# Fp32 values and first scores without splits, contiguous score ring, ten unused matmuls on TensorE

## The edit

Values and probabilities stay in fp32, and weighing is one fp32 matmul where it was three fp32r passes; the same holds for the value sinks. The scores of the first 28 units are one fp32 matmul on unsplit K and Q (the lower 64 rows of Q are zero for those groups) in place of two passes. K goes straight into the band in fp32 and is split for later groups only. VectorE writes the masked scores into a contiguous ring of four, and ScalarE's exponential writes them from there into the strided buffer. The copy of the transposed probabilities is made by VectorE for even units and by ScalarE for odd ones. GpSimd splits the first four weight tiles. TensorE begins with ten matmuls of the identity that nothing reads. Loads are reordered.

```diff
-    EARLY_Q = 3
-    EARLY_W = 2
+    EARLY = LEAD // GROUP
+    EARLY_W = 4
+    P_RING = 3
+    N_RING = 4
...
-        kq_raw = sb("kq_raw", [P, 2, 2, GROUP * P], F32, band)
-        bv_raw = sb("bv_raw", [P, 2, GROUP * D], F32, band)
-        sink_raw = sb("sink_raw", [P, DM], F32, band)
+        q_raw3 = sb("q_raw3", [P, 3, GROUP * P], F32, band)
+        bk_raw = sb("bk_raw", [P, H, BAND], F32, band)
         bkT = sb("bkT", [P, H, BAND], F32R, band)
         bq_hi = sb("bq_hi", [P, 2, GROUP * P], F32R, band)
         bq_lo = sb("bq_lo", [P, 2, GROUP * P], F32R, band)
-        bv = sb("bv", [P, 2, 2, DM], F32R, band)
-        bvs = sb("bvs", [P, 2, DM], F32R, band)
+        bv = sb("bv", [P, 2, DM], F32, band)
+        bvs = sb("bvs", [P, DM], F32, band)
+        bnegs = sb("bnegs", [P, N_RING, BAND], F32, band)
         bprobs = sb("bprobs", [P, 2, BAND, GROUP], F32, band)
-        bpT = sb("bpT", [P, 2, 2, 3 * P], F32R, band)
+        bpT = sb("bpT", [P, P_RING, 3 * P], F32, band)
         band_bias = sb("band_bias", [P, 4, BAND], BF16, band)
...
+            def load_k(k):
+                if EARLY + 2 <= k:
+                    sp.wait_ge(kq_ready, k - EARLY - 1)
+                elif 4 <= k:
+                    sp.wait_ge(u_scored, GROUP * (k - 1))
+                sp.dma_start(bk_raw[:, heads_of(k), own_cols(k)], k_pack[k]).then_inc(k_loaded[k % 4], 16)
+            def load_q(k):
+                if EARLY + 3 <= k:
+                    sp.wait_ge(kq_ready, k - EARLY - 2)
+                elif 3 <= k:
+                    sp.wait_ge(u_scored, GROUP * (k - 2))
+                sp.dma_start(q_raw3[:, k % 3, :], q_pack[k]).then_inc(q_loaded[k % 3], 16)
             def load_v(k):
...
+                if 4 <= k:
+                    sp.wait_ge(u_pv, GROUP * (k - 1))
+                sp.dma_start(bv[:, (k // 2) % KT % 2, GROUP * D * (k % 2):GROUP * D * (k % 2 + 1)], v_pack[k]
+                             ).then_inc(bv_loaded[k % 4], 16)
+            def load_sinks(bt):
                 if bt:
...
+                    sp.wait_ge(u_scored, H * KT * bt)
+                    sp.wait_ge(u_pv, H * KT * bt)
+                sp.dma_start(bk_raw[:, :, 0:SINK_CAP], ks_pack[bt].rearrange("p (h n) -> p h n", h=H)
+                             ).then_inc(ks_loaded, 16)
+                sp.dma_start(bvs[:, :], vs_pack[bt]).then_inc(vs_loaded, 16)
...
-            load_kq(0)
-            load_kq(1)
+            load_k(0)
+            load_q(0)
             load_v(0)
+            load_k(1)
+            load_q(1)
             def banded():
                 load_v(1)
+                load_k(2)
+                load_q(2)
                 load_weights(0, 0)
-                load_k_sinks(0)
-                load_kq(2)
+                load_k(3)
+                load_v(2)
+                load_v(3)
+                load_sinks(0)
+                load_q(3)
                 load_weights(0, 1)
-                load_v(2)
-                load_kq(3)
                 for k in range(4, GROUPS):
-                    load_v(k - 1)
-                    load_kq(k)
-                    if k < 11:
-                        for i in range(2 * k - 6, 2 * k - 4):
+                    load_k(k)
+                    load_q(k)
+                    if k < EARLY:
+                        load_weights(0, k - 2)
+                    elif k < EARLY + 6:
+                        for i in range(2 * k - 9, min(2 * k - 7, FT)):
                             load_weights(0, i)
-                    if k == 5:
-                        load_v_sinks(0)
+                    load_v(k)
                     if k == 13:
-                        load_k_sinks(1)
-                    if k == 16:
+                        load_sinks(1)
+                    if k == 15:
                         store_y(0)
-                    if k == 17:
-                        load_v_sinks(1)
-                    if k == 22:
+                    if k == 21:
                         store_y(1)
...
+            def split_k(heads, cols, done):
+                pool.tensor_scalar(bkT[:, heads, cols], bk_raw[:, heads, cols], 1.0, 0.0, ALU.mult, ALU.add
+                                   ).then_inc(bk_high, 1)
+                splits[0] += 1
+                pool.wait_ge(bk_high, splits[0])
+                pool.tensor_tensor(bkT[D:P, heads, cols], bk_raw[D:P, heads, cols],
+                                   bkT[D:P, heads, cols].bitcast(F32), ALU.subtract).then_inc(done, 1)
             def split_kq(k):
...
+                pool.wait_ge(k_loaded[k % 4], 16 * (k // 4 + 1))
+                pool.wait_ge(q_loaded[k % 3], 16 * (k // 3 + 1))
+                if k >= EARLY + 2:
                     pool.wait_ge(u_scored, GROUP * (k - 1))
...
+                r = k % 2
+                pool.tensor_scalar(bq_hi[:, r, :], q_raw3[:, k % 3, :], 1.0, 0.0, ALU.mult, ALU.add
+                                   ).then_inc(bq_high, 1)
+                split_k(heads_of(k), own_cols(k), bk_low)
+                lows[0] += 1
+                pool.wait_ge(bq_high, k - EARLY + 1)
+                pool.wait_ge(bk_low, lows[0])
+                pool.tensor_tensor(bq_lo[:, r, :], q_raw3[:, k % 3, :], bq_hi[:, r, :].bitcast(F32),
                                    ALU.subtract).then_inc(kq_ready, 1)
...
+            def split_earlier(k):
+                pool.wait_ge(k_loaded[(k - 2) % 4], 16 * ((k - 2) // 4 + 1))
+                for cols in (own_cols(k - 2), slice(0, SINK_CAP)):
+                    split_k(heads_of(k), cols, bk_low)
+                    lows[0] += 1
+                    pool.wait_ge(bk_low, lows[0])
+            def split_sinks(bt):
                 pool.wait_ge(ks_loaded, 16 * (bt + 1))
...
+                pool.wait_ge(u_scored, H * KT * bt)
+                split_k(slice(0, H), slice(0, SINK_CAP), ks_ready)
+                pool.wait_ge(ks_ready, bt)
+            splits, lows = [0], [0]
...
+                for i in range(2):
+                    weight_high(0, i)
+                    weight_low(i)
+                pool.wait_ge(ks_loaded, 16)
+                split_earlier(EARLY)
+                for i in range(2, EARLY_W):
+                    weight_high(0, i)
+                    weight_low(i)
+                split_earlier(EARLY + 1)
+                split_kq(EARLY)
+                split_kq(EARLY + 1)
                 for blk in range(BLOCKS - 1):
                     for i in range(FT):
                         for e in events(i, 0) + events(i, 1):
                             s = slot_of(blk, e)[0]
                             if s is not None:
                                 slot(s)
-                        if blk == 0 and i + EARLY_W + 1 < FT:
-                            weight_low(i + EARLY_W + 1)
+                        if blk == 0 and i + EARLY_W < FT:
+                            weight_low(i + EARLY_W)
...
                 def pT_part(u):
                     act.wait_ge(u_turned, u + 1)
-                    if u >= 2:
-                        act.wait_ge(u_pv, u - 1)
+                    if u >= P_RING:
+                        act.wait_ge(u_pv, u - P_RING + 1)
                     cols = turned_cols(u)
-                    nc.scalar.activation(bpT[:, u % 2, HI, 0:cols], turn_bank(u)[:, 0:cols], ACT.Copy
-                                         ).then_inc(u_pT_high, 1)
+                    nc.scalar.activation(bpT[:, u % P_RING, 0:cols], turn_bank(u)[:, 0:cols], ACT.Copy
+                                         ).then_inc(pT_by_act, 1)
                 def exp(u):
                     qt, m, i = unit(u)
-                    at = bprobs[:, u // GROUP % 2, key_cols(i), m % GROUP]
+                    cols = key_cols(i)
                     act.wait_ge(u_negs, u + 1)
-                    nc.scalar.activation(at, at, ACT.Exp, scale=-1.0, bias=neg_max[:, m:m + 1],
+                    if u >= 2 * GROUP:
+                        act.wait_ge(u_turned, u // GROUP * GROUP - GROUP)
+                    nc.scalar.activation(bprobs[:, u // GROUP % 2, cols, m % GROUP], bnegs[:, u % N_RING, cols],
+                                         ACT.Exp, scale=-1.0, bias=neg_max[:, m:m + 1],
                                          accum_out=row_sum[:, qt % 2, m:m + 1]).then_inc(u_exp, 1)
...
-                    if u >= 2 * GROUP:
-                        dve.wait_ge(u_turned, u // GROUP * GROUP - GROUP)
+                    if u >= N_RING:
+                        dve.wait_ge(u_exp, u - N_RING + 1)
                     nc.vector.tensor_tensor_reduce(
-                        out=bprobs[:, u // GROUP % 2, cols, m % GROUP], in0=score_bank(u)[:, cols],
-                        in1=band_bias[:, kind, cols], scale=-SCALE,
-                        scalar=3.0e38, op0=ALU.add, op1=ALU.min, accum_out=neg_max[:, m:m + 1]
+                        out=bnegs[:, u % N_RING, cols], in0=score_bank(u)[:, cols], in1=band_bias[:, kind, cols],
```

(165 more changed lines are left out.)

73 lines of the change are left out of this document (removed).

## The computation

```python
# q, k, v: (2, 8, 768, 64) fp32; n_sink 4, window 128
scores = scale * np.matmul(q, k.transpose(0, 1, 3, 2))
keep = (pos[None, :] < n_sink) | ((rel >= 0) & (rel < window))
scores = np.where(keep, scores, -1e9)
a = np.exp(scores - np.max(scores, axis=-1, keepdims=True))
a = a / (np.sum(a, axis=-1, keepdims=True) + 1e-09)
x = np.matmul(a, v)                      # regrouped to (1536, 512)
h = np.maximum(x @ w_in, 0.0)            # w_in (512, 2048), w_out (2048, 512)
x = h * h @ w_out
h = x @ w_in2
g = (a[0] + a[1]*h + a[2]*h**2 + a[3]*h**3) / (1 + abs(b[0])*abs(h) + abs(b[1])*h**2 + 1e-6)
return g @ w_out2
```

## Where the time went without the edit

| | |
|---|---|
| median of 3 runs | 725.2 us (723.95 to 727.53) |
| the profiled execution | 728.82 us, span 726.8 us |
| TensorE busy | 695.8 us (96%), 3888 matmuls |
| TensorE weight loads | 662.6 us (91%) |
| VectorE, ScalarE, GpSimd busy | 487.5, 413.5, 372.4 us |
| chain that ended last | PE 84%, DVE 6%, POOL 4%, issue 3% |

### One profiled run, no edit

How to read it: one execution, slowest core, us unless ns; L and a number is a source line. 1 busy time by engine, 2 the same in 40 slices (tenths; PEclk the granted TensorE clock), 3 DMA queues, 4 the chain that set the end, 5 groups by cost and what they waited for, 6 DMA issues and landing times.

```text
span 726.8 us, 10617 instructions
## 1 busy us (share of the span) xinstructions
PE 695.8 (96%) x3888; PEld 662.6 (91%) x3888; DVE 487.5 (67%) x714; ACT 413.5 (57%) x861; POOL 372.4 (51%) x376
## 2 busy tenths in 40 slices
PE   3999989999999999999999997999999999999996
PEld 2998989999999999999999997889988998998995
DVE  6664465564465554554445665799989889898985
ACT  3764446554545544554432223677787787778774
POOL 5666157675242350530002221777867767776773
PEclk9999999999999999999999998999999999999999
DMA  6654211112221113100003332000210120001001
GB/s 204 212 216 158 86 37 37 44 37 73 88 88 37 37 37 124 37 8 1 1 1 130 131 116 92 1 1 1 88 43 1 45 86 1 1 1 43 1 1 44
DMA packets 14507, 43.50 MB, mean 60 GB/s; under 512 B 1648, under 2 KB 4976, under 8 KB 13936
## 3 DMA queue, kind: packets, MB, share of 16 engines
q1 hardware_dynamic: 14448, 42.74, 16.9%
HBM read 36.44 MB, written 6.29 MB: 59 GB/s over the span
## 4 chain that ended last, share of the span: by engine, by line
PE 84%; DVE 6%; POOL 4%; issue 3%; ACT 2%; DMA 1%; POOLq 0%; DVEq 0%; SPq 0%; ACTq 0%
PE h_ps L1125 22%; PE y_ps L1137 17%; PE y_ps L1356 16%; PE s_ps L1125 8%; PE o_ps L1202 6%; PE o_ps L1125 4%; PE s_ps L1170 3%; PE s_ps L1185 3%; PE y_ps L1202 1%; DVE s_ps L874 1%; DVE sq L837 1%; PE o_ps L1212 1%; PE y_ps L1170 1%; POOL weights L426 1%; DVE o_ps L874 1%
## 5 line engine op out<-in xcount | busy, mean ns | idle before, releaser
L1125 PE MATMUL h_ps<-xT,weights 128*128 128x384 f32 x960 | 194.8, 346 | 3.4 <-DVE xT L961 1.5
L1125 PEld LDWEIGHTS h_ps<-xT,weights 128*128 128x128 f32 x960 | 171.5, 192 | 6.2 <-issue 3.0
L1137 PE MATMUL y_ps<-hid,weights 128*128 128x384 f32 x768 | 156.3, 343 | 0.0
L1356 PE MATMUL y_ps<-weights,hid 128*128 128x512 f32 x576 | 144.7, 395 | 4.1 <-POOL hid L553 4.1
L1137 PEld LDWEIGHTS y_ps<-hid,weights 128*128 128x128 f32 x768 | 134.9, 190 | 0.0
L1356 PEld LDWEIGHTS y_ps<-weights,hid 128*128 128x128 f32 x576 | 107.1, 188 | 26.1 <-POOL hid L553 5.9
L649 ACT ACTIVATE bprobs<-bprobs,neg_max 128x288 f32<-128x288 f32 (+2 forms) x96 | 73.5, 766 | 58.4 <-DVE neg_max L920 56.9
L837 DVE TENSOR_TENSOR sq<-sq 128x384 f32<-128x384 f32 x64 | 44.6, 696 | 80.2 <-ACT sq L581 80.1
L439 POOL TENSOR_SCALAR bq_hi<-kq_raw 128x512 fp32r<-128x512 f32 x21 | 13.4, 640 | 148.0 <-PE s_ps L1170 132.2
L544 POOL TENSOR_TENSOR q_buf<-h_abs,q_buf 128x384 f32<-128x384 f32 x64 | 65.0, 1016 | 45.3 <-ACT q_buf L604 43.5
L553 POOL TENSOR_TENSOR hid<-p_buf,hid 128x384 fp32r<-128x384 f32 x64 | 65.6, 1025 | 41.2 <-ACT hid L760 40.8
(11 more groups left out here) (104 smaller groups left out, 1082.2 us busy)
## 6 DMA issues: line engine op xcount, KB each, us to landing
weights_raw<-in_w_pack SPq DMA_DIRECT2D x32, 512.0 KB, 3.7
kq_raw<-in_kq_pack SPq DMA_DIRECT2D x24, 512.0 KB, 3.9
bv_raw<-in_v_pack SPq DMA_DIRECT2D x24, 128.0 KB, 2.1
y_scratch<-xT SPq DMA_DIRECT2D x2, 1536.0 KB, 5.3
xT<-y_scratch SPq DMA_DIRECT2D x2, 1536.0 KB, 6.6
out_y<-out_stage SPq DMA_DIRECT2D x3, 768.0 KB, 3.5
out_y<-out_stage SPq DMA_DIRECT2D x3, 256.0 KB, 2.0
sink_raw<-in_vs_pack SPq DMA_DIRECT2D x2, 256.0 KB, 5.1
```

What stands on the lines that cost most here:

```text
L1125: ins = nc.tensor.matmul(bank, weights[:, i, wp, W_IN, t * P:(t + 1) * P], x, start=(t == 0 and n == 0), stop=(t == KC - 1 and n == 2))
L1137: ins = nc.tensor.matmul(y_ps[:, m, 0:NT], weights[:, i, wp, W_OUT, m * P:(m + 1) * P], hid[:, i % 2, gp, :], start=(i == 0 and n == 0), s ...
L1356: ins = nc.tensor.matmul(y_bank(turn, t), hid2[:, i % RING, gp, t * P:(t + 1) * P], weights[:, i, wp, W_OUT, :], start=(i == 0 and n == 0) ...
```

## Expected

TensorE was taken as the limit where the change acts. From 725 us came off 13 (steady weighing), 12 (lead at full pace), 3 (start) and 3 (layer 1 starting at full pace), giving 694 us, range 674 to 714.

## On the chip

New time over old: 0.9445, so faster.

The changed kernel takes 686.1 us (680.7 to 686.8, four runs) where the kernel before takes 724.6 us (723.2 to 727.5, four runs). The ratio is 0.9445, with a 95% interval of 0.9396 to 0.9494. The profiled execution took 680.7 us, span 678.9 us; it is the fastest of its kernel, and the profiled one of before was the slowest of its own, so their distance of 47.9 us is some 9 us more than that of the medians.

What follows compares the result with a forecast made beforehand.

Steps and rivals of the forecast that it cites:

- TensorE limits the stretches where the change acts: Lead and later attention units: TensorE is the limit, with lead units following each other every 2.19 us.
- Weighing in layer 1 is worth 13 us: 68 steady units: two fp32 matmuls for six split passes save 0.22 us each, 15 us, less about 2 for sinks.
- The ten identity matmuls are part of what gives the lead its full pace: Start of the lead: ten matmuls keep TensorE occupied before the data, helping give full pace in most of the lead.
- The fp32 matmuls of the lead hold the full pace: Lead, 28 units: fp32 matmuls stream more columns per microsecond, so full pace is expected in most of it.
- A unit of the lead is bound near 1.5 us by ScalarE and VectorE, and the lead and an earlier start give 15 us in all: Lead: 28 times 0.65 is 18 us, of which perhaps 12 survive; the sum also takes off 3 for the start.
- 3 us more because layer 1 starts at full pace: Start of layer 1: TensorE enters it at full pace, worth 3 us more.
- The other side, about 750 us: Weights brought four times: steady units lose 15 us, half-pace lead 11 more; slower by over 0.5% had chance 0.09.

## Review

### Why the forecast of a gain was right and its size a little short

The main cause: one fp32 matmul weighs the values in less TensorE time than three split passes of 64 columns did (0.36 instead of 0.67 us for a unit of attention), and in the lead, the 28 units ahead of layer 1, fp32 matmuls also bring TensorE to its full pace. TensorE is the limit in nearly all of the span, so both reach the end: put alone into the kernel before, TensorE's part of the lead gained 11.1 us and that of the later units 15.5, together 26.6 of the 38.5 us. The rest needed other parts of the change and is not tied to single ones. In profiled executions layer 1 begins at 44.23 instead of 69.72 us (25.5 us), and layer 1 itself takes 365.0 instead of 387.9 us, of which some 5 us are a pause of the kernel before that may be chance. The median falls from 724.6 to 686.1 us; 694 us was forecast, with 674 to 714 as the range.

- **TensorE limits the stretches where the change acts.** Right. In layer 1 the fp32 weighing put in alone, with all splits still made, gave 15.5 us (708.3 against 723.8 us).
- **Weighing in layer 1 is worth 13 us.** Slightly low. The price of an fp32 matmul of 64 columns was put at 0.22 us, twice the 0.11 us of a split pass. It measured 0.18: 0.36 us for two where six passes took 0.67. Times 68 units that is 21 us; the run with this alone gave 15.5 us. Where the other 5 or so stay is not shown; the forecast allowed 2 for the sinks. The Trainium skill's page "FP8 and Floating Point Precision", section "TensorE Precision Notes", has true fp32 as 4 passes through the array; the trace roughly agrees for many columns, where a score of 288 takes 0.54 us at full pace and 4 times 288 columns at 2.4 GHz would be 0.48, an estimate from that page's figure. It does not for few: by the same estimate 64 columns would take 0.11 us, and the trace has 0.18.
- **The ten identity matmuls are part of what gives the lead its full pace.** Wrong: they bring it early, but the lead does not need them. This step rested on keeping TensorE occupied before the data comes. With them the changed kernel is at full pace from its first score, at 8.48 us. Without them the first score starts at 6.23 us, full pace comes by itself between 12 and 13.1 us, layer 1 begins 0.7 us later, and the kernel took 682.6 us, as fast as with them. Put alone into the kernel before, they gave a granted clock of 0.99 (the 2.4 GHz level) until 15 us, then 0.50 until 82 us, and layer 1 began at 70.17 us.
- **The fp32 matmuls of the lead hold the full pace.** Right. The kernel before with only these matmuls changed rose to full pace near 28.6 us, before its layer 1 began, while split passes stayed at 0.50 with TensorE busy for 40.67 of 42 us. The Trainium skill's page "TensorE: Matmul & The Clock Gate", section "What's actually happening", says that the default state is throttled and that the clock is set by "how busy the PE has been recently". The rise behind fp32 work agrees; the 40.67 of 42 us at half pace do not, if busy is read as the profile's busy time.
- **A unit of the lead is bound near 1.5 us by ScalarE and VectorE, and the lead and an earlier start give 15 us in all.** Too pessimistic, and the term that was mis-sized. The forecast also read the six split passes of a unit as 1.12 us; by the distance of starts they take 1.28 us (from 43.67 to 44.95 in the trace of the kernel before). In the changed kernel units follow each other every 1.16 us with TensorE still the limit, since ScalarE and VectorE share the copies of the probabilities and VectorE's masked score fell from 0.67 to 0.45 us. The lead is 25.5 us shorter. TensorE's instructions alone, in the kernel before, shortened it by 7.7 us (712.8 us in all, 11.1 gained); the other 17.8 needed the rest of the change. Taken back one at a time from the changed kernel, the second copy of the probabilities lengthens the lead by 3.7 us and the strided score by 5.8, of which about 3 are a stretch at half pace that this run fell into (granted clock 0.50 from 21 to 25 us). In time neither stands apart from the changed kernel: 687.3 and 688.4 against 686.1 us. If these parts add up, which no run tests, 8 us or so are left for the splits of Q, K and V, the order of the loads and the earlier full pace together; these were not separated.
- **3 us more because layer 1 starts at full pace.** There, but it hardly shows in the sum. The kernel before with fp32 matmuls in the lead alone has an unedited layer 1, at full pace again by 70.87 us, and took 377.0 us for it; with the ten unused matmuls alone it stood at half pace until 82 us and took 382.1. The changed kernel needed 365.0 us for layer 1 and the one with fp32 weighing alone 366.5, although the latter stood at half pace until about 78 us: the changed kernel's scores waited 5.5 us for VectorE's maximum, the other's 0.9, which is about what the pace gives. Each of these lengths is from one profiled execution.
- **The other side, about 750 us, needed weights brought four times, 0.45 us a matmul.** It measured 0.18 to 0.20 at full pace.

### What to carry to other kernels

Where a matmul has few columns, count what one pass really costs in the trace before splitting fp32 into several passes: at 64 columns three split passes took 0.33 us and one fp32 matmul 0.18. Read TensorE's pace from the distance between starts of like matmuls, since busy time does not tell it: here split passes busy for 40.67 of 42 us stayed at half pace, fp32 matmuls in their place reached full pace, and the pace that ten unused matmuls gave ahead of split passes was gone after 15 us. When an engine's part is shortened, see what the others hand it: here TensorE's part alone gave 7.7 of the 25.5 us in the lead. And before a longer stretch is put down to the part taken back, look whether the pace in it is the same.

### What the runs showed of the hardware that was not expected

The granted clock reads 1.00 in the lead of the kernel before, yet its units stand 2.19 us apart and twelve matmuls of 384 columns take 4.18 us. With the ten matmuls ahead, the same units, again 2.19 us apart, stand in a stretch whose granted clock reads 0.50. So in these traces the column did not show the half pace of a kernel that had not yet left it once, for the first 80 us of the kernel before; the distances of starts did.

Ahead of layer 1, pauses of 1.82, 2.14 and 2.18 us were followed by half pace (0.58 granted from 48 to 52 us in the first) and pauses of 1.76 and 1.77 us by full pace. Yet in the lead of the changed kernel without the ten matmuls another pause of 1.82 us was followed by full pace. So the length of the pause alone did not decide it in these traces; what else did is open.

The profiled execution of the changed kernel has a mean granted clock of 1.000 and took 680.7 us; its four other executions on record read 0.989 to 0.997 and took 684.0 to 686.8 us. Read as time at 1.2 GHz, that is 4 to 15 us of each, an estimate. So the profiled execution is by this reading the one that never fell back, and the others have stretches at half pace that no trace here shows.
